# Turning the next round's tokens quarter by quarter in one spare PSUM bank, and holding back round 0's later weight loads

### What does this kernel compute?

```python
# attention, per head: state = gamma * state + outer(k_t, v_t); y_t = scale * q_t @ state
# q, k, v: (4, 8, 768, 64) -> x: (3072, 512)
def _moe_ref(x, w_gate, w1, w2):              # E = 8 experts, D = 512, F = 1024
    cap = N // E
    ...                                       # greedy: best (token, expert) pair first, cap tokens each
    for e in range(E):
        mask = assigned == e
        out[mask] = np.maximum(x[mask] @ w1[e], 0.0) @ w2[e]

def _moe2_ref(x, w_in, w_out):                # F = 2048
    h = x @ w_in
    return (np.maximum(h, 0.0) + np.log1p(np.exp(-np.abs(h)))) @ w_out
```

### What does the change do?

Before, the next round's quarters were turned in pairs, quarters 0 and 1 at the end of step 22 and quarters 2 and 3 at the end of step 23, each in a bank of its own out of the three rotating work banks. Now the quarters stand one by one: quarter 0 in step 22 ahead of the second layer's matmuls, quarter 1 behind them, and quarters 2 and 3 likewise in step 23. All four use bank 3, which the second network's three output tiles leave free; so quarter k waits until quarter k-1 has been read by ACT and DVE (`xT_ready`). The work banks are then shared out by step number alone. Round 0's own turn keeps its four banks. Apart from this, SyncE waits for all three token gathers of round 0 before it starts the third expert weight load and those behind it.

```diff
@@ moe_plan
         quarter(2)
+        if more and i >= per_round - 2:
+            plan.append(("turn", r + 1, 2 * (i - per_round + 2)))
...
         if more and i >= per_round - 2:
-            half = i - per_round + 2
-            plan.append(("turn", r + 1, range(half * KD // 2, (half + 1) * KD // 2)))
+            plan.append(("turn", r + 1, 2 * (i - per_round + 2) + 1))
@@ banks
-        def work_bank(user):
-            return WORK + work_user[user] % N_WORK
+        def work_bank(s):
+            return WORK + s % N_WORK
+
+        def turn_bank(r, k):
+
+            return ACC + k if r == 0 else ACC + KD - 1
@@ sync_program
+                if turn == 2:
+
+                    for j in range(TJ):
+                        w.wait_ge(ld_tok[j], 16)
                 if turn < X_RING:
                     w.wait_ge(kept_summed, 2 * (n - X_RING + 1))
@@ turn_tokens
                     if r > 0:
-                        work_free(w, ("turn", r, k))
-                    mm = e.transpose(psum[:, b, j * P:(j + 1) * P], rows_io[:, j, k * P:(k + 1) * P], ident)
+
+                        if k == 0:
+                            w.wait_ge(mT_ready, r * KD)
+                        else:
+                            w.wait_ge(xT_ready, r * KD + k)
+                    mm = e.transpose(psum[:, turn_bank(r, k), j * P:(j + 1) * P], rows_io[:, j, k * P:(k + 1) * P], ident)
@@ expert_out, first slice of a round
-                    if r == 0:
-                        w.wait_ge(xT_ready, d + 1)
-                    elif d == KD - 1:
-                        w.wait_ge(mT_ready, r * KD)
+                    if r == 0 or d == KD - 1:
+                        w.wait_ge(xT_ready, r * KD + d + 1)
@@ turn_high (ACT) and turn_low (DVE)
-                    b = ACC + k if r == 0 else work_bank(("turn", r, k))
+                    b = turn_bank(r, k)
```

More of the change, by code:

```diff
@@ L360, in seconds_upto @@
             return r * (per_round - 2) + (i + 1 if i < FE else i)
[L363 to L370, removed]
         def attention_parts(n):
@@ L406, in second_read, with work_free @@
                 w.wait_ge(second_done, seconds_upto(s))
[L408 to L416, removed]
+        def work_free(w, s):
+            if s >= N_WORK:
+                r, i = divmod(s - N_WORK, per_round)
                 if i < FE:
-                    w.wait_ge(a_ready, of[0] + 1)
+                    w.wait_ge(a_ready, s - N_WORK + 1)
                 else:
                     w.wait_ge(soft_done, r * FM + i - FE + 1)
-        def work_bank(user):
-            return WORK + work_user[user] % N_WORK
+        def work_bank(s):
+            return WORK + s % N_WORK
+        def turn_bank(r, k):
+            return ACC + k if r == 0 else ACC + KD - 1
         N_HALF = 2 * KEPT
@@ L693, in turn_tokens @@
             def turn_tokens(r, ks):
[L694 to L697, removed]
+                order = [(j, k) for j in range(TJ) for k in ks] if r == 0 else [(j, k) for k in ks for j in range(TJ)]
+                for j, k in order:
                     w.wait_ge(ld_tok[j], 16 * (r + 1))
                     if r > 0:
-                        work_free(w, ("turn", r, k))
-                    mm = e.transpose(psum[:, b, j * P:(j + 1) * P], rows_io[:, j, k * P:(k + 1) * P], ident)
+                        if k == 0:
[3 more added lines that the diff above has]
+                    mm = e.transpose(psum[:, turn_bank(r, k), j * P:(j + 1) * P], rows_io[:, j, k * P:(k + 1) * P], ident)
                     if j == TJ - 1:
@@ L713, in first_layer @@
                 r, i = divmod(s, per_round)
-                o, (wh, wl) = psum[:, work_bank(("step", s)), 0:CAP], weights(s, 0)
+                o, (wh, wl) = psum[:, work_bank(s), 0:CAP], weights(s, 0)
                 xh, xl = (xT_hi, xT_lo) if i < FE else (mT_hi, mT_lo)
                 weights_split(w, s, 0)
-                work_free(w, ("step", s))
+                work_free(w, s)
                 for k in range(half * KD // 2, (half + 1) * KD // 2):
@@ L790, in tensor_program @@
                 elif what == "turn":
-                    turn_tokens(*of)
+                    turn_tokens(of[0], of[1:])
         def scalar_program(e):
@@ L877, in act @@
                 r, i = divmod(s, per_round)
-                o, a = psum[:, work_bank(("step", s)), 0:CAP], s % A_RING
+                o, a = psum[:, work_bank(s), 0:CAP], s % A_RING
                 w.wait_ge(first_done, s + 1)
@@ L925, in scalar_program @@
                 elif what == "turn":
-                    turn_high(*of)
+                    turn_high(of[0], of[1:])
         def vector_program(e):
@@ L1198, in low @@
                 if i < FE:
-                    e.scalar_tensor_tensor(out=a_lo[:, a, :], in0=psum[:, work_bank(("step", s)), 0:CAP], scalar=0.0,
+                    e.scalar_tensor_tensor(out=a_lo[:, a, :], in0=psum[:, work_bank(s), 0:CAP], scalar=0.0,
                                            in1=a_hi[:, a, :].bitcast(F32), op0=ALU.max, op1=ALU.subtract).then_inc(a_ready, 1)
@@ L1209, in act @@
                     w.wait_ge(soft_act, 3 * m + 3)
-                    e.scalar_tensor_tensor(out=q, in0=psum[:, work_bank(("step", s)), 0:CAP], scalar=0.0, in1=q,
+                    e.scalar_tensor_tensor(out=q, in0=psum[:, work_bank(s), 0:CAP], scalar=0.0, in1=q,
                                            op0=ALU.max, op1=ALU.add).then_inc(soft_done, 1)
@@ L1245, in vector_program @@
                 elif what == "turn":
-                    turn_low(*of)
+                    turn_low(of[0], of[1:])
         def gpsimd_program(e):
```

### Where does the old version spend its time?

One profiled execution on the slowest core, in us unless ns is written; L12 is line 12 of the kernel. 1 busy time (PEld: TensorE's weight loads), 2 busy tenths in 40 slices (PEclk: granted clock), 3 DMA queues, 4 the chain that ended last, 5 costly groups with the idle time before them and its releaser, 6 DMA issues.

```text
span 1040.6 us, 17046 instructions
## 1 busy us (share of the span) xinstructions
PE 1008.1 (97%) x6145; PEld 901.2 (87%) x6145; DVE 731.1 (70%) x2509; ACT 517.8 (50%) x1052; POOL 158.3 (15%) x146
## 2 busy tenths in 40 slices
PE   8999888899999999999999999999999999999997
PEld 7999744788889888988898889988998899989996
DVE  2899978777788778877887789678967643454321
ACT  1465645435453546354635453545354545463543
POOL 3799902000110001000200010001100110011001
PEclk9999989999999999999999999999999999999999
DMA  9888624510241014201430133013301241033000
GB/s 355 300 291 273 221 85 144 187 41 1 81 145 60 1 64 142 79 1 61 132 92 1 61 118 105 1 61 97 128 1 61 93 153 39 1 111 113 1 1 31
DMA packets 30276, 102.31 MB, mean 98 GB/s; under 512 B 3952, under 2 KB 4080, under 8 KB 30064
## 3 DMA queue, kind: packets, MB, share of 16 engines
q1 hardware_dynamic: 26352, 88.63, 25.7%
q0 software_dynamic: 3840, 12.59, 3.6%
HBM read 88.62 MB, written 12.58 MB: 97 GB/s over the span
## 4 chain that ended last, share of the span: by engine, by line
PE 75%; DVE 11%; POOL 7%; ACT 2%; issue 2%; DMA 2%; SPq 0%; POOLq 0%; DVEq 0%
PE psum L708 24%; PE psum L710 23%; PE psum L709 23%; POOL product L1278 4%; DVE tally L1002 2%; DVE hits L998 2%; POOL kdec L1268 1%; DVE wa_lo L1190 1%; DVE wb_lo L1193 1%; POOL qdec L1264 1%; PE psum L574 1%; PE psum L643 1%; DMA gate_rows<-gate 1%; PE psum L632 1%; ACT wa_hi L862 1%
## 5 line engine op out<-in xcount | busy, mean ns | idle before, releaser
L1210 DVE SCALAR_TENSOR_TENSOR soft<-psum,soft 128x384 f32<-128x384 f32 x128 | 71.2, 556 | 130.6 <-ACT soft L891 130.3
L708 PE MATMUL psum<-mT_hi,kept 128*128 128x384 f32 x416 | 145.6, 350 | 1.5 <-DVE soft L1210 1.5
L710 PE MATMUL psum<-mT_hi,kept 128*128 128x384 f32 x416 | 140.0, 337 | 0.0
L709 PE MATMUL psum<-mT_lo,kept 128*128 128x384 f32 x416 | 139.9, 336 | 0.0
L887 ACT ACTIVATE soft<-psum 128x384 f32<-128x384 f32 x128 | 62.8, 491 | 133.8 <-PE psum L710 133.2
L710 PE MATMUL psum<-kept,a_lo 128*128 128x512 f32 x312 | 123.6, 396 | 0.0
L709 PE MATMUL psum<-kept,a_hi 128*128 128x512 f32 x312 | 123.2, 395 | 0.0
L708 PE MATMUL psum<-kept,a_hi 128*128 128x512 f32 x312 | 121.3, 389 | 0.0
L1291 POOL DMA_INDIRECT rows_io<-x_rows,tok x24 | 25.2, 1050 | 584.9 <-DVE tok L1176 580.0
L897 ACT CAST a_hi<-soft 128x384 fp32r<-128x384 f32 x128 | 65.7, 513 | 92.8 <-DVE soft L1210 92.8
L708 PE MATMUL psum<-a_hi,wb_hi 128*128 128x384 f32 x256 | 87.7, 343 | 1.7 <-DVE a_lo L1199 1.7
(11 more groups left out here) (159 smaller groups left out, 2267.8 us busy)
## 6 DMA issues: line engine op xcount, KB each, us to landing
w_raw<-w_expert SPq DMA_DIRECT2D x64, 512.0 KB, 3.7
chunk<-qkv SPq DMA_DIRECT2D x48, 512.0 KB, 6.0
w_raw<-w_mlp SPq DMA_DIRECT2D x37, 512.0 KB, 3.5
x_rows<-row SPq DMA_DIRECT2D x24, 256.0 KB, 2.8
gate_cols<-gate_c SPq DMA_DIRECT2D x1, 2048.0 KB, 16.6
qtab<-c_qtab SPq DMA_DIRECT2D x5, 256.0 KB, 9.9
mask<-c_mask SPq DMA_DIRECT2D x1, 512.0 KB, 5.4
rows_io<-x_rows,tok POOLq DMA_INDIRECT x24, 3.5
```

The source lines that it names most:

```text
L708: e.matmul(o, lh, rh, start=start, stop=False, skip_group_check=True)
L709: e.matmul(o, lh, rl, start=False, stop=False, skip_group_check=True)
L710: return e.matmul(o, ll, rh, start=False, stop=stop, skip_group_check=True)
L1210: e.scalar_tensor_tensor(out=q, in0=psum[:, work_bank(("step", s)), 0:CAP], scalar=0.0, in1=q, op0=ALU.max, op1=ALU.add).then_inc(soft_don ...
```

### How long did it take before?

| what | value |
|---|---|
| median of 3 runs | 1044.62 us (1042.82 to 1048.59) |
| the profiled execution: its own time | 1042.53 us |
| its span | 1040.6 us |
| PE busy | 1008.1 us (97%) |
| DVE busy | 731.1 us (70%) |
| ACT busy | 517.8 us (50%) |
| mean granted TensorE clock | 0.991 of full speed |

### Faster or slower?

Change in run time: +2.0%.

The changed kernel took 1065.0 us, the median of four runs (1062.94 to 1066.36), against 1044.21 us for four runs of the kernel before: a ratio of 1.0197 with a 95% interval of 1.0167 to 1.0227, so 20.8 us slower. The profiled execution took 1062.94 us, with a span of 1061.0 us.

A forecast was written before the change was run, and what follows sets the result against it. TensorE, busy for 97% of the span, was taken to bound the kernel. From 1044.6 us, plus 21 us of new boundary waits, less 1.5 us for the held loads, the forecast was about 1064 us, between 1056 and 1070.

The forecast's parts named there:

- wait for its own bank: At each of seven round boundaries, bank 3 makes TensorE wait 3.5 us, net 3.0 us; 21 us in all.
- 1.5 us won by the held loads: Round 0's start: held loads bring the last gather forward, worth at most 1.7 us plus the chain's gain; 1.5 us taken off.
- they stand behind the step's softplus: Steps 22 and 23: ACT and DVE read quarters 0 and 2 only after the whole softplus, at 291.94 and 296.60 us.
- 2.1 us (ahead of quarter 1): Step 22: TensorE reaches quarter 1 at about 289.83, quarter 0 is read at 291.94; about 2.1 us of waiting.
- 1.4 us (ahead of quarter 3): Step 23: TensorE reaches quarter 3 at 295.23, quarter 2 is read at 296.60; a wait of 1.4 us.
- 0.5 us of old waits: Each round boundary: existing waits the change could remove, under 0.5 us, taken off the 3.5 us of new ones.
- The other side: Quarters 0 and 2 read during second-layer matmuls, no new waits: 3 us and 1.5 us gained, 1040 us; within 0.5%: chance 0.05.

### Why was the prediction right?

**The change was forecast to make TensorE wait for its own bank, some 3.0 us at each round boundary, 21 us in all, less 1.5 us won by the held loads; that wait, 17.1 us in 14 listed pieces, is the main cause of the 20.8 us lost.** A quarter here is one of four groups of three transposes. Quarter 1 of the next round's tokens cannot overwrite bank 3 before ACT and DVE have read quarter 0, and quarter 3 not before they have read quarter 2. In the changed kernel's trace TensorE waits for exactly these readings 14 times, 17.1 us together; no such wait exists before. From the first to the seventh boundary a round takes 3.2 us longer on average (652.40 against 633.07 us for six). Seven times 3.2 us, less the 2.0 us that the held loads win alone, is 20.4 us. With the same order on TensorE but three rotating banks the kernel took 1046.09 us, all 14 waits gone; without the held loads, but with the one bank, it took 1068.0 us, all 14 still there.

**Why the readers are late was also forecast: they stand behind the step's softplus.** ACT and DVE work their lists in order. Quarter 0 is complete at about 286.6 us, but ACT copies it at 288.89, directly behind the high part of the softplus (288.47), and DVE finishes it at 289.96. With ACT's and DVE's reading moved ahead of the softplus, and nothing else changed, quarter 0 was copied 0.37 us after the last transpose began and no transpose waited for a reading; the kernel took 1048.94 us. In step 22 the softplus itself was late at DVE by 0.78 us, since routing work of a later round stands ahead of it in DVE's list; at the last boundary, where there is none, the reading was done 3.71 us after the softplus began and not 4.46 us, as at the first. No run took the routing work out by itself. The forecast took its lateness from rows that had this delay in them, and did not name it. The Trainium skill, "PSUM — Partial Sum Buffer", section "Engine vs sequencer instructions", says that the queues of ScalarE and VectorE are strict FIFO; the trace agrees, with the copy held for 2.3 us beside finished data until the softplus ahead of it was through.

**The sizes of the two waits were put at 2.1 us (ahead of quarter 1) and 1.4 us (ahead of quarter 3); at the first boundary 1.38 us is listed for each.** The second is exact. Of the first, a part had another name: quarter 0 now comes some 2 us earlier than the old turn did, ahead of its data, and its transposes wait for the gathered rows, 0.55 us at the first boundary and 4.8 us at all seven. From the start of the quarter's turn to the second layer's first matmul it is therefore 1.01 us (285.30 to 286.31), where quarter 2 takes 0.25 us (292.49 to 292.74). These 0.76 us and the 1.38 us make 2.1 us. The forecast didn't have this wait. It adds little to the sum, since quarter 1 has to wait for the late reading anyway: where TensorE stands still earlier, it stands still less afterwards. At the last two boundaries the wait for the rows was 1.12 and 0.83 us and the one ahead of quarter 1 only 0.27 and 0.33 us. What the wait for the rows costs by itself shows where the bank's wait is away: with three banks, a round is 0.5 us longer than before (636.21 against 633.07 us for six).

**The boundary came out at 3.2 us, not 3.0, and that they lie so close is in part luck.** The forecast took off 0.5 us of old waits at each boundary, where the rows before have 1.5 us in all, 0.2 us a boundary; by its own rows its sum was 3.3 us. The listed waits are 21.9 us at seven boundaries (17.1 for the readings, 4.8 for the rows), 3.1 us each, and less the old 0.2 us that would give 2.9. The likely rest is that a listed wait is counted from the end of the last matmul: those of the second layer last 0.39 us but follow each other every 0.23 us, so each break costs some 0.16 us beyond its listed idle time, and there are about two more of them at a boundary than before. That is worked out from the rows and was not tested.

**The held loads were put at a gain of 1.5 us; alone they won 2.0 us.** Before, round 0's third weight load started at about 182.5 us, between the token gathers, and was in flight with them. With it held back, the gathers land 3.9 us after issue in place of 5.6, and the first matmul of round 0 comes 8.30 us after the first gather's issue, not 10.23. By the medians this can't be told from nothing (a ratio of 0.9992, 0.9973 to 1.0011): it is 0.2% of the kernel. Set against runs of the kernel before at the same mean clock, the kernel with the held loads alone is 1.7 us faster, an estimate from 25 and 10 recorded times. In the changed kernel's profiled execution some 1.4 us of it was given back by TensorE's clock, as told below.

**The other side, that ACT and DVE would have read quarters 0 and 2 while the second layer ran, was given little chance, and rightly for this order.** It fails by the order of two lists: once their reading was put ahead of the softplus, both waits vanished. The 1040 us that went with this case did not come even then (1048.94 us), since it had no term for the wait for the gathered rows.

### What carries over to other kernels?

Before a buffer is made to serve twice, look for the place of its reader in the reader's own list, not for the reader's length: here two readings of 0.5 us each held TensorE for over 1 us because a softplus stood ahead of them, and at most boundaries routing work ahead of that. An instruction moved earlier wins nothing if what it feeds is not moved with it, and it may overtake the data that it needs. Where one engine is busy for 97% of the span, price a change by the waits it can remove (here 0.2 us a round) against those it can make. And where the time of a run goes with its mean granted clock, compare runs at equal clock before calling a small difference nothing or something: here that made 1.7 us visible that the medians hid.

### What did the runs show of the hardware?

In all six profiled executions TensorE's granted clock is at its lower level for several us somewhere between 126 and 158 us, ahead of round 0. Inside round 0 it fell for some 3.3 us in two of the six and not in the other four, at the same place of the program. In the changed kernel, windows of two us (length; busy time and instructions of PE, its weight loads, DVE, ACT and POOL; then the granted clock, the DMA share and GB/s):

```profile
194.00:196.00 2.00, 0.22 (x3) 0.02 (x2) 1.90 (x11) 0.62 (x1) 0.00 (x0) 1.00 0.83 266
196.00:198.00 2.00, 2.00 (x9) 2.00 (x10) 1.90 (x11) 0.11 (x1) 0.00 (x0) 0.64 0.63 254
198.00:200.00 2.00, 2.00 (x8) 2.00 (x7) 2.00 (x5) 0.50 (x1) 0.00 (x0) 0.51 0.04 16
200.00:202.00 2.00, 2.00 (x14) 1.84 (x13) 1.16 (x8) 1.00 (x2) 0.00 (x0) 1.00 0.44 131
```

TensorE had been nearly idle from 194 to 196 us, waiting 1.78 us for a tally; then eight matmuls began in two us where fourteen did once the clock was back: the lower of its two levels, 1.2 GHz. The wait for the tally does not always bring the slow stretch. The same stretch of the program with the held loads alone, where that wait was 1.81 us and ended at 198.22:

```profile
196.00:198.00 2.00, 0.41 (x3) 0.09 (x1) 1.90 (x10) 0.62 (x1) 0.00 (x0) 1.00 0.87 272
198.00:200.00 2.00, 1.78 (x11) 1.78 (x12) 1.90 (x12) 0.42 (x1) 0.00 (x0) 1.00 0.66 254
200.00:202.00 2.00, 2.00 (x14) 1.84 (x13) 2.00 (x5) 0.54 (x2) 0.00 (x0) 1.00 0.09 37
```

Here the clock stayed at 1.00. With three banks the slow stretch was there (0.50 from 198 to 200 us); with the readers ahead of the softplus it was not, after a wait of 1.98 us. Its price shows in the way from the first matmul of round 0 to the turn of step 22: 98.78 us in the changed kernel (186.52 to 285.30) against 97.39 us with the readers ahead (186.17 to 283.56), 1.4 us for the same work. What decides it the runs do not show; a gain of 2 us in one profiled execution can be hidden by it.
